# Gated scan and two MLPs: the order of three copies, and a wait of TensorE for its own product

### What is the reference?

```python
f = lower_bound + (1 - lower_bound) * sigmoid(f_logit)
h = f[:, t] * h + (1 - f[:, t]) * x[:, t]        # for each token t
x = y.reshape(6080, 256)
h = x @ w_in;  x = maximum(0.01 * h, h) @ w_out  # leaky MLP
h = x @ w_in2; x = where(h > 0, h, exp(h) - 1) @ w_out2   # ELU MLP
```

### Which lines change?

ScalarE copies tile 0's bank ahead of tile 1's two banks instead of behind them. In steps 25 and 73 (the second step of the first pair of 508 columns, `r` = 4 and 10), TensorE waits until the product that it has just issued (`S2`, `T2`) is complete, and only then goes on to `down12`. All else is as it was.

```diff
@@ scalar engine, step(s)
                 if s % H == 0 and s > 0:
                     r = s // H
+                    copy_sums(r, 0, 0)
                     copy_sums(r, 1, 0)
                     copy_sums(r, 1, 1)
-                    copy_sums(r, 0, 0)
@@ tensor engine, step(s)
                 pe.wait_ge(snap1_ready, s + 1)
                 product(s, S2, T2, a, False).then_inc(m6_done, 1)
                 if s > 0:
+                    if r % PAIRS == PAIRS - WIDER and p == 1:
+
+                        pe.wait_ge(m6_done, s + 1)
                     down12(s - 1)
```

### What did one profiled run look like?

One profiled execution on the slowest core, in us unless ns is written; L12 is line 12 of the kernel. 1 busy time (PEld: TensorE's weight loads), 2 busy tenths in 40 slices (PEclk: granted clock), 3 DMA queues, 4 the chain that ended last, 5 costly groups with the idle time before them and its releaser, 6 DMA issues.

```text
span 1002.5 us, 12390 instructions
## 1 busy us (share of the span) xinstructions
PE 996.1 (99%) x4365; PEld 820.5 (82%) x4365; DVE 816.0 (81%) x1062; ACT 619.0 (62%) x954; POOL 45.3 (5%) x69
## 2 busy tenths in 40 slices
PE   9999999999999999999999999999999999999998
PEld 6888888888888888888888888888888888888886
DVE  7565888788788788788888888889888888888785
ACT  8654645545544544556676776766676767666665
POOL 0132100000000000012210000000000000000000
PEclk9999999999999999999999999999999999999999
DMA  5402101200300300102130020010011011001001
GB/s 188 167 21 104 63 1 34 92 1 1 124 1 1 125 1 1 63 14 102 43 115 1 1 83 1 1 70 13 1 42 42 1 43 41 1 1 42 1 1 42
DMA packets 18319, 42.41 MB, mean 42 GB/s; under 512 B 1745, under 2 KB 9041, under 8 KB 18257
## 3 DMA queue, kind: packets, MB, share of 16 engines
q1 hardware_dynamic: 17968, 41.49, 11.9%
q10 hardware_dynamic: 288, 0.13, 0.0%
HBM read 29.16 MB, written 12.45 MB: 42 GB/s over the span
## 4 chain that ended last, share of the span: by engine, by line
PE 99%; DMA 0%; ACT 0%; SPq 0%; issue 0%; DVE 0%; DVEq 0%
PE y_ps L1085 17%; PE y_ps L1087 17%; PE y_ps L1086 17%; PE a_ps L1076 8%; PE a_ps L1078 8%; PE a_ps L1077 8%; PE c_ps L1078 4%; PE c_ps L1077 4%; PE c_ps L1076 4%; PE b_ps L1078 2%; PE b_ps L1077 2%; PE b_ps L1076 2%; PE a_ps L1133 1%; PE a_ps L1131 1%; PE a_ps L1132 1%; DMA f_in<-f_logitT 0%
## 5 line engine op out<-in xcount | busy, mean ns | idle before, releaser
L1085 PE MATMUL y_ps<-g_hi,w_out_hi 128*128 128x506 f32 (+1 forms) x760 | 296.5, 390 | 0.0
L1086 PE MATMUL y_ps<-g_lo,w_out_hi 128*128 128x506 f32 (+1 forms) x760 | 296.2, 390 | 0.0
L1087 PE MATMUL y_ps<-g_hi,w_out_lo 128*128 128x506 f32 (+1 forms) x760 | 296.1, 390 | 0.0
L1085 PEld LDWEIGHTS y_ps<-g_hi,w_out_hi 128*128 128x128 f32 x760 | 143.3, 189 | 31.8 <-issue 1.3
L1087 PEld LDWEIGHTS y_ps<-g_hi,w_out_lo 128*128 128x128 f32 x760 | 143.3, 189 | 29.4
L1086 PEld LDWEIGHTS y_ps<-g_lo,w_out_hi 128*128 128x128 f32 x760 | 143.3, 189 | 29.3
L541 ACT CAST g_hi<-e 128x1012 fp32r<-128x1012 f32 (+1 forms) x87 | 91.0, 1046 | 103.6 <-DVE e L867 103.6
L1077 PE MATMUL a_ps<-x_lo,w_in_hi 128*128 128x506 f32 (+1 forms) x352 | 137.2, 390 | 0.0
L1078 PE MATMUL a_ps<-x_hi,w_in_lo 128*128 128x506 f32 (+1 forms) x352 | 137.2, 390 | 0.0
L1076 PE MATMUL a_ps<-x_hi,w_in_hi 128*128 128x506 f32 (+1 forms) x352 | 137.1, 390 | 0.0
L881 DVE TENSOR_TENSOR g_lo<-e,g_hi 128x1012 fp32r<-128x1012 f32 (+1 forms) x87 | 105.4, 1212 | 5.9 <-ACT g_hi L541 1.0
(11 more groups left out here) (152 smaller groups left out, 1471.8 us busy)
## 6 DMA issues: line engine op xcount, KB each, us to landing
w_in_raw<-w_in SPq DMA_DIRECT2D x16, 256.0 KB, 3.0
mid<-result SPq DMA_DIRECT2D x8, 506.0 KB, 3.4
x_in<-mid SPq DMA_DIRECT2D x4, 1012.0 KB, 5.1
outT<-result SPq DMA_DIRECT2D x8, 506.0 KB, 3.2
f_in<-f_logitT SPq DMA_DIRECT2D x6, 506.0 KB, 4.8
x_in<-xT SPq DMA_DIRECT2D x6, 506.0 KB, 5.8
c<-w_in SPq DMA_DIRECT2D x8, 256.0 KB, 5.3
result<-w_out SPq DMA_DIRECT2D x8, 256.0 KB, 6.0
```

The costliest lines, as they stand in the source:

```text
L1085: nc.tensor.matmul(out, w_out_hi[:, p, at], hi, start=(p == 0 and j == 0), stop=False)
L1086: nc.tensor.matmul(out, w_out_hi[:, p, at], lo, start=False, stop=False)
L1087: last = nc.tensor.matmul(out, w_out_lo[:, p, at], hi, start=False, stop=(p == H - 1 and j == 1))
```

### What were the times without the change?

| What | Value |
|---|---|
| median of 3 runs (lowest, highest) | 1004.71 us (1004.12, 1004.73) |
| the profiled execution: its time, its span | 1004.3 us, 1002.5 us |
| mean granted TensorE clock | 0.999 |
| busy: TensorE, VectorE, ScalarE | 996.1 (99%), 816.0 (81%), 619.0 us (62%) |
| TensorE's share of the chain of waits that ended last | 99% |
| steps of 506 columns, s = 10, 42, 48 | 10.21, 10.20, 10.21 us |
| steps 9 and 17 (506 columns) | 10.48, 10.49 us |
| steps 25 and 33 (508 columns) | 10.52, 10.52 us |
| steps 26, 27, 74, 75 (508 columns) | 10.30 us each |
| step 73 (508 columns) | 10.30 us |

### What happened to the run time?

New time over old: 1.0021, so close to no change.

The changed kernel takes 1006.87 us (median of 10 runs, 1006.16 to 1008.12) against 1004.63 us (10 runs beside it, 1004.12 to 1005.50). The ratio is 1.0021 with a 95% interval of 1.0013 to 1.0029: about 2.2 us slower, with an interval of 1.3 to 2.9 us.

What follows compares the result with a forecast made beforehand. TensorE was taken to bound the kernel, at 99% of the span. The sum was 1004.71 - 0.1 (gaps) + 0.3 (wait in step 73) = 1004.9 us; it predicted 1004.8 us, range 1002.5 to 1005.4 us.

Steps and rivals of the forecast that it cites:

- The three copies take as long as before, so the chain of work behind them does not move.: Behind ScalarE's copies in a leaky step, snapshot, addition and low half of g stay put; g_lo ends at 350.01 us.
- The four gaps of the leaky MLP: TensorE loses 0.28, 0.29, 0.22 and 0.22 us in steps 9, 17, 25, 33; only 0.1 us is won back.
- The added wait costs nothing in step 25 and 0.3 us in step 73.: TensorE's drain falls into the wait for g_lo in step 25; nothing covers it in step 73, about 0.3 us.
- The strongest way to slower: Both drains cost 0.35 us, nothing of the gaps is won, each boundary pays a second 0.09 us restart: 1005.8 us.
- The rival on the fast side: Drain resets 508-column spacing: 30 steps give back 0.06 us each, 1.8 us; about 1002.2 us; faster over 0.2%: chance 0.2.

### Why was the prediction wrong?

The main cause of the 2.2 us is the order of the copies in the ELU MLP. At each of its six pair boundaries, where one pair of tiles ends and its sums are copied out, ScalarE now stands idle for 0.83 to 0.86 us until the count for tile 0's last down-products goes up, with two copies behind it whose banks were ready. (That count goes up once for two banks; the one that ScalarE copies was complete 0.68 us earlier at the boundary that was read.) What it does next comes later, and with it the low half of `g`, the values that TensorE's next down-products read: 0.56 us later at that boundary. There it had been 0.43 us early, and TensorE now waits. Steps 41, 49, 57, 65 and 81 became 0.26 to 0.33 us longer, 1.5 us together; step 73 became 0.26 us longer when only the copies were changed. With the old order put back in the ELU MLP alone and all else of the change kept, the kernel took 1005.16 us instead of 1006.87 us.

The prediction was 1004.8 us with a range up to 1005.4 us (its own sum gave 1004.9 us), by these steps:

- **The three copies take as long as before, so the chain of work behind them does not move.** This is the step that failed. Their length stayed (1.54 us), but in the ELU MLP their start moved. The prediction read ScalarE's rows at one leaky boundary, where ScalarE comes to the copies at 345.66 us and all three banks are complete. For the six ELU boundaries its sum had no term: they had no gap before, and that the new order could make one was put at nothing without a reason. They cost 0.26 to 0.33 us each.
- **The four gaps of the leaky MLP, 1.01 us together, are hardly won: 0.1 us.** Right, by the mechanism that it gave. With tile 0 first in the leaky MLP alone the steps behind the boundaries still took 10.46 to 10.55 us, and the time was 1004.47 against 1004.63 us, no measurable difference. The gap went from the first group of down-products, which needs tile 0's banks, to the second, which needs the low half of `g`. That the copies' length is behind it was shown by moving two of them behind the next snapshot: the four steps fell to 10.20 and 10.30 us.
- **The added wait costs nothing in step 25 and 0.3 us in step 73.** Half right. In step 25 it was not free: TensorE's own product ends 0.11 us after the low half of `g`, and the step takes 10.65 us with the wait against 10.47 us without (tile 0 first in both). In step 73 the wait alone cost 0.34 us, near the forecast, though the parts of the forecast (0.16 us for the drain and 0.09 us for the restart) make only 0.25 us; beside the gap that the copies make there it added 0.08 us (10.64 against 10.56 us).
- **The strongest way to slower, 1005.8 us,** added two drains of 0.35 us and a second restart of 0.09 us at four boundaries to a kernel that keeps all its gaps, and had no term for ScalarE's wait. The measured time lies above it.
- **The rival on the fast side: a drain resets the spacing of the 508-column matmuls, 1.8 us shorter.** The prediction held against it that step 26 took 10.30 us after the pause in step 25. The spacing does have a second value, but the added wait did not bring it: with the wait it was gone. In the traces without the wait, tile 0 first gave seven steps (26 to 32) of 10.20 us; with the wait they took 10.30 us. This 0.7 us, the 0.18 and 0.08 us in steps 25 and 73, and 0.05 us the other way in step 33 come, up to rounding, to the 0.90 us by which steps 0 to 87 are longer with the wait than with the copies alone. The times differ by 0.86 us (1006.87 against 1006.01 us), which by their intervals is not clear of noise.

The sum in the traces of before and after: four ELU steps 1.26 us, step 81 0.26 us, step 73 0.34 us, step 25 0.13 us, 1.99 us in all, where 1.91 us are measured over steps 0 to 87; the small rest lies in steps that differ by 0.02 us or less.

### What carries over to other kernels?

A reorder inside an engine's queue has to be checked at every kind of place where it runs: ask when the engine gets there and which of the moved operations is ready by then. An operation that waits for the latest producer belongs behind those that are ready. Look also at what the wait counts: here the bank was complete 0.68 us before the semaphore that stood for it and for a second bank. Where an engine waits for several things in turn, removing the first wait pays only if the next is satisfied earlier too; here it was held by the sum of the copies' durations.

### What did the runs show of the hardware?

Matmuls of 508 columns have two spacings at the same granted clock (1.00, the level of 2.4 GHz): a step of 45 takes 10.20 us (227 ns each) or 10.30 us (229 ns each). In these traces the short spacing of 508 columns is that of 506, whose full steps away from the boundaries took 10.19 to 10.23 us. Each stretch kept its spacing from one pause of TensorE to the next (one trace of each kernel):

| Kernel | steps 26 to 32 | steps 34 to 39 |
|---|---|---|
| before; the whole change; tile 1's copies one step later in the leaky MLP; tile 0 first in the leaky MLP alone, with the wait | 10.30 | 10.30 |
| without the wait: tile 0 first in both MLPs; tile 0's copy between tile 1's two; tile 0 first in the leaky MLP alone | 10.20 | 10.30 |
| the wait alone | 10.30 | 10.20 |

In the ELU MLP, steps 74 to 80 and 82 to 85 took 10.30 us in all eight traces. The short spacing in steps 26 to 32 came in the three traces with the same restart in step 25 (0.35 and 0.33 to 0.34 us from start to start) and in none of the other five; after restarts of 0.40 and 0.34 us in step 33 the same three kernels ran at 10.30 us. What in a restart selects the spacing stays open.

The Trainium skill's page "TensorE: Matmul & The Clock Gate" (section "Back-to-back issue gap") gives N / 2.4 + 2.5 ns as the gap of a single matmul of N columns at the full clock; an estimate by it is 213 ns for 506 and 214 ns for 508 columns. The streams of matmuls here show 227 ns, and 227 or 229 ns, so the measurement decides.
